# Four chained matrix products of a fused two-layer kernel written by Strassen's scheme, with two of four blocks of the gate clipped and squared on ScalarE

**Profile.** How to read it: one execution, slowest core, us unless ns; L and a number is a source line. 1 busy time by engine, 2 the same in 40 slices (tenths; PEclk the granted TensorE clock), 3 DMA queues, 4 the chain that set the end, 5 groups by cost and what they waited for, 6 DMA issues and landing times.

```text
span 1082.1 us, 16465 instructions
## 1 busy us (share of the span) xinstructions
PE 1069.4 (99%) x6624; PEld 1016.7 (94%) x6624; DVE 444.3 (41%) x786; ACT 297.4 (27%) x561; POOL 53.7 (5%) x44
## 2 busy tenths in 40 slices
PE   7999999999999999999999999999999999999998
PEld 5899999999989999999999999999999999999997
DVE  5557645444454454454444476222222212222211
ACT  4434322222222222222222344222222222222211
POOL 0101100101001111001111000000000000000000
PEclk9999999999999999999999999999999999999999
DMA  8944221212121121211220141101101010101000
GB/s 271 267 136 156 79 68 51 66 50 60 41 68 41 39 69 39 70 40 39 69 78 1 47 152 56 59 27 33 59 1 59 0 58 0 58 0 58 0 30 30
DMA packets 75468, 68.35 MB, mean 63 GB/s; under 512 B 3600, under 2 KB 60944, under 8 KB 75408
## 3 DMA queue, kind: packets, MB, share of 16 engines
q1 hardware_dynamic: 70032, 59.07, 17.8%
q10 hardware_dynamic: 5376, 8.39, 2.1%
HBM read 52.76 MB, written 14.68 MB: 62 GB/s over the span
## 4 chain that ended last, share of the span: by engine, by line
PE 97%; DMA 2%; DVE 0%; issue 0%; SPq 0%; ACT 0%
PE h_ps L435 26%; PE acc_ps L454 25%; PE h_ps L516 12%; PE attn_ps L516 12%; PE acc_ps L543 12%; PE h_ps L471 3%; PE attn_ps L384 2%; PE attn_ps L414 2%; PE attn_ps L403 2%; PE attn_ps L410 1%; DMA stage<-in_w_t 1%; DMA qkv<-in_w_t 1%; DVE slots_b L743 0%; SPq L281 0%; ACT slots_b L578 0%
## 5 line engine op out<-in xcount | busy, mean ns | idle before, releaser
L435 PE MATMUL h_ps<-x_parts,slots_a 128*128 128x384 f32 x1536 | 290.3, 338 | 2.3 <-issue 2.3
L454 PE MATMUL acc_ps<-g_parts,slots_b 128*128 128x384 f32 x1536 | 284.3, 334 | 0.0
L435 PEld LDWEIGHTS h_ps<-x_parts,slots_a 128*128 128x128 f32 x1536 | 265.4, 188 | 10.3 <-issue 6.6
L454 PEld LDWEIGHTS acc_ps<-g_parts,slots_b 128*128 128x128 f32 x1536 | 267.9, 188 | 0.0
L516 PE MATMUL h_ps<-x_parts,slots_a 128*128 128x384 f32 x768 | 144.8, 336 | 0.0
L516 PE MATMUL attn_ps<-x_parts,slots_a 128*128 128x384 f32 x768 | 143.4, 334 | 0.0
L866 DVE TENSOR_TENSOR gate<-gate,attn_ps 128x384 f32<-128x384 f32 x64 | 35.5, 554 | 259.5 <-PE attn_ps L516 259.5
L543 PE MATMUL acc_ps<-slots_b,g_parts 128*128 128x512 f32 x576 | 141.9, 393 | 0.0
L516 PEld LDWEIGHTS h_ps<-x_parts,slots_a 128*128 128x128 f32 x768 | 136.2, 188 | 4.8
L516 PEld LDWEIGHTS attn_ps<-x_parts,slots_a 128*128 128x128 f32 x768 | 134.0, 188 | 0.0
L796 DVE SCALAR_TENSOR_TENSOR gate<-gate 128x384 f32<-128x384 f32 x128 | 72.0, 562 | 137.9 <-ACT gate L594 137.8
(11 more groups left out here) (41 smaller groups left out, 465.5 us busy)
## 6 DMA issues: line engine op xcount, KB each, us to landing
qkv<-in_k SPq DMA_DIRECT2D x24, 256.0 KB, 2.6
qkv<-in_v SPq DMA_DIRECT2D x24, 256.0 KB, 3.0
qkv<-in_q_t SPq DMA_DIRECT2D x24, 256.0 KB, 3.8
k_cols<-in_k_t SPq DMA_DIRECT2D x24, 256.0 KB, 4.3
x_scratch<-attn_work ACTq DMA_DIRECT2D x8, 768.0 KB, 5.0
attn_work<-x_scratch SPq DMA_DIRECT2D x8, 768.0 KB, 4.9
out<-qkv SPq DMA_DIRECT2D x24, 256.0 KB, 2.1
stage<-in_w_out SPq DMA_DIRECT2D x19, 256.0 KB, 2.9
```

What stands on the lines that cost most here:

```text
L435: last = nc.tensor.matmul(h_ps[j % 2][:, 0:TILE], slots_a[:, j, w, kc * P:(kc + 1) * P], x_parts[:, t % 2, x, kc, :], start=(kc == 0 and ( ...
L454: last = nc.tensor.matmul(acc_ps[m][:, 0:TILE], slots_b[:, j, w, m * P:(m + 1) * P], g_parts[:, j % 2, x, :], start=(j == 0 and (w, x) == ...
```

**Old kernel.**

| | us |
|---|---|
| median of 3 runs (lowest to highest) | 1084.86 (1084.15 to 1085.02) |
| profiled execution, its own time | 1083.9 |
| span of the profile | 1082.1 |
| TensorE matmul busy | 1069.4 (99%), 6624 matmuls |
| TensorE weight load busy | 1016.7 (94%) |
| VectorE busy | 444.3 (41%) |
| ScalarE busy | 297.4 (27%) |
| GpSimd busy | 53.7 (5%) |
| granted TensorE clock | 1.00 of full speed over the span |
| moved by DMA | 68.35 MB |

**Task.**

```python
# y[t] = scale * q[t] @ state;  state = gamma * state + k[t]^T v[t]      -> x (3072, 512)
h = x @ w_in                                   # (512, 2048)
g = where(h >= 1, h, where(h <= -1, 0, (h + 1)**2 / 4))
x1 = g @ w_out                                 # (2048, 512)
out = ((x1 @ w1) * (x1 @ w2)) @ w3 @ w_out2    # (512, 1024) twice, (1024, 1024), (1024, 512)
```

**Patch.** The four products x @ w_in, g @ w_out, x1 @ [w1 w2] and p @ fold are each cut into two by two blocks and computed with seven block products in place of eight (Winograd's form: four sums of weight blocks, four of activation blocks, seven additions of results). Three matmuls with the high and low parts still stand for one product. Each product is now a phase over all tokens: 32 steps `up`, then `down` for four batches, 32 steps `up2`, then `down` again for the second layer. The gate's output and the products p go to memory between phases and are loaded again. A step of `up` has 7 products of 6 matmuls of 384 columns; an entry of `down` has 12 such matmuls, with 4 entries for each of 28 products in the first layer and 2 in the second. The sums of blocks are made on GpSimd (`unit_sums`, `x_sums`, `down_sums`, `x1_sums`), the additions of results in SBUF from copies (`snap`, on ScalarE) and PSUM (`add`, on VectorE). The gate of blocks C22 and C21 is clipped and squared by three ScalarE activations; C11 and C12 keep the VectorE operation. The order of the retention is kept, but all six chunks of a batch come before the batch's first step. No loops are left in the program. w3 @ w_out2 is still computed by itself, without the scheme.

```diff
-                for kc in range(KD):
-                    for w, x in PASSES:
-                        last = nc.tensor.matmul(h_ps[j % 2][:, 0:TILE], slots_a[:, j, w, kc * P:(kc + 1) * P],
...
+            def product(bank, unit, p, slot, starts):
+                region, op = unit_op(unit, p)
+                for kc in range(2):
+                    for w, x in PASSES:
+                        last = nc.tensor.matmul(ps[:, bank, 0:TB],
+                                                weights[:, region, op, w, kc * P:(kc + 1) * P],
+                                                x_parts[:, slot, x, kc * TB:(kc + 1) * TB],
...
+            def up(n, p):
+                b, q = divmod(n, QUADS)
+                bank_a, bank_b = up_banks(n)
+                if p == 1:
+                    if n >= 3:
+                        pe.wait_ge(gate_done[C21], n - 2)
...
+                if p == 6:
+                    pe.wait_ge(up_s1, n + 1)
+                elif p == 5:
+                    pe.wait_ge(up_added[C11], n + 1)
+                elif p == 7:
+                    pe.wait_ge(up_u2, n + 1)
+                elif p == 3:
+                    pe.wait_ge(up_z5, n + 1)
+                elif p == 4:
+                    pe.wait_ge(up_added[C22], n + 1)
+                last = product(bank_a if p in (1, 6, 7, 4) else bank_b, UP_UNIT + q, p, X_SLOT[p], p in (1, 2, 5))
+                last.then_inc(up_done[p], 1)
...
+            def down(ph, p, b, first_waits=()):
...
+                for e in range(ph.entries):
+                    x_no = ph.entry(p, b, e)
+                    slot = ph.ring[x_no % 5]
+                    pe.wait_ge(ph.lo, x_no + 1)
+                    for mp in range(2):
+                        for jj in range(2):
...
+                            for w, x in PASSES:
+                                last = nc.tensor.matmul(ps[:, lo + mp, 0:TB],
...
+            for n in range(LAST + 1):
+                b, q = divmod(n, QUADS)
+                chunk = CPB * (b + 1) + q - 1 if b < BATCH - 1 and 1 <= q <= CPB else None
+                if chunk is not None:
+                    attn_scores(chunk)
+                up(n, 6)
+                up(n, 5)
+                if n < LAST:
+                    up(n + 1, 1)
+                up(n, 7)
+                if chunk is not None:
+                    attn_out(chunk)
+                up(n, 3)
+                if n < LAST:
+                    up(n + 1, 2)
+                up(n, 4)
...
+            def relu(c, n):
...
+                nc.scalar.activation(dst, src, ACT.Relu, bias=half[:, 0:1], scale=0.5
+                                     ).then_inc(clipped[c] if c in (C22, C21) else relu_done[c], 1)
+                if c in (C22, C21):
+                    act.wait_ge(clipped[c], 2 * n + 1)
+                    nc.scalar.activation(dst, dst, ACT.Relu, bias=half[:, 1:2], scale=-1.0).then_inc(clipped[c], 1)
+                    act.wait_ge(clipped[c], 2 * n + 2)
+                    nc.scalar.activation(dst, dst, ACT.Square, bias=half[:, 1:2], scale=-1.0).then_inc(relu_done[c], 1)
...
+            def snap(c, n):
...
+                p, bank, done = {C11: (1, bank_a, up_s1), C12: (6, bank_a, up_u2), C22: (5, bank_b, up_z5)}[c]
+                act.wait_ge(up_done[p], n + 1)
+                nc.scalar.copy(g_buf[:, n % 2, c, :], ps[:, bank, 0:TB]).then_inc(done, 1)
...
+            def unit_sums(unit):
...
+                nc.gpsimd.tensor_tensor(s1, a21, a22, ALU.add).then_inc(unit_step, 1)
+                nc.gpsimd.tensor_tensor(a21, a11, a21, ALU.subtract)
+                pool.wait_ge(unit_step, steps + 1)
+                nc.gpsimd.tensor_tensor(s2, s1, a11, ALU.subtract).then_inc(unit_step, 1)
...
+            def x_sums(b):
...
+                pool.wait_ge(y_scaled, CPB * (b + 1))
+                nc.gpsimd.tensor_tensor(t1, blocks[B12], blocks[B11], ALU.subtract).then_inc(x_summed, 1)
...
+            def down_sums(ph, p, b):
...
+                    nc.gpsimd.tensor_tensor(ph.operand(p, b, e), ph.raw_of(left, b, e), ph.raw_of(right, b, e),
+                                            ALU.subtract).then_inc(ph.summed, 1)
...
+            def add(c, n):
...
+                dve.wait_ge(up_done[p], n + 1)
+                dve.wait_ge(snapped, n + 1)
+                block_ = g_buf[:, n % 2, c, :]
+                nc.vector.tensor_tensor(block_, ps[:, bank, 0:TB], block_, ALU.add).then_inc(up_added[c], 1)
...
+            def gate(c, n):
...
+                if c in (C11, C12):
+                    nc.vector.scalar_tensor_tensor(out=u, in0=u, scalar=1.0, in1=u, op0=ALU.min,
+                                                   op1=ALU.mult).then_inc(squared[c], 1)
+                    dve.wait_ge(squared[c], n + 1)
+                nc.vector.tensor_tensor(dst, u, h, ALU.max).then_inc(gate_done[c], 1)
```

More of the change, by code:

```diff
@@ L54 @@
[L54 to L71, removed]
@@ L74 @@
[L74 to L87, removed]
@@ new lines @@
+B11, B12, B21, B22 = range(4)
+PREP = [1, 2, 6, 5, 7, 3, 4]
+RAW_BLOCK = {1: B11, 2: B21, 3: B22}
+T_SLOT = {6: 0, 5: 1, 7: 2, 4: 3}
+T_ORDER = [5, 6, 7, 4]
+X_SLOT = {1: 0, 2: 1, 6: 2, 5: 3, 7: 4, 3: 5, 4: 6}
+X2_SLOT = {1: 5, 2: 2, 6: 3, 5: 4, 7: 0, 3: 1, 4: 6}
+UNIT_COLUMN = [0, 1, 4, 5, 6, 3, 2]
+DOWN = [(1, 0)]
+for _b in range(BATCH):
+    DOWN += [(p, _b) for p in (2, 5, 6, 3, 7)]
+    DOWN += [(1, _b + 1)] if _b + 1 < BATCH else []
+    DOWN += [(4, _b)]
+DOWN_NO = {key: n for n, key in enumerate(DOWN)}
@@ L118, in retention_two_layers, with sems @@
[L118 to L126, removed]
+        def sems(name, count):
+            return [sem(f"{name}{n}") for n in range(count)]
+        weights = sb("weights", 0, [P, 8, UNIT_OPS, 2, 256], F32R)
@@ L223, in out2_slot @@
[L223 to L245, removed]
@@ new lines, in _ @@
+            store_g(C12, LAST)
+            sp.wait_ge(*unit_lo(STAGED_UNIT))
+            load_raw(B12, 0)
+            store_g(C21, LAST)
+            for s in range(2):
+                for c in range(4):
+                    sp.wait_ge(g_stored[s][c], 16 * (LAST + 1) // 2)
+            load_raw(B22, 0)
+            for b in range(BATCH):
+                more = b + 1 < BATCH
+                if not more:
+                    load_unit(UP2_UNIT)
+                store_x1(C11, b)
+                if not more:
+                    load_unit(UP2_UNIT + 1)
+                    load_unit(UP2_UNIT + 2)
+                if more:
+                    load_raw(B11, b + 1)
+                else:
+                    load_x1(0)
+                    load_unit(UP2_UNIT + 3)
+                store_x1(C12, b)
+                if more:
+                    load_raw(B21, b + 1)
+                    load_raw(B12, b + 1)
+                else:
+                    load_unit(UP2_UNIT + 4)
+                store_x1(C22, b)
+                if more:
+                    load_raw(B22, b + 1)
+                else:
+                    load_unit(UP2_UNIT + 5)
+                store_x1(C21, b)
@@ new lines, in _ @@
+            load_unit(UP2_UNIT + 6)
+            load_unit(UP2_UNIT + 7)
+            load_x1(1)
+            for n in range(LAST + 1):
+                b, q = divmod(n, QUADS)
+                if b in (1, 2) and q == 1:
+                    load_x1(b + 1)
+                if LAST - 6 <= n < LAST - 2:
+                    load_unit(DOWN2_UNIT + n - (LAST - 6))
+                if n == LAST - 5:
+                    load_raw2(B11, 0)
+                if n == LAST - 4:
+                    load_raw2(B21, 0)
+                if n > 0:
+                    store_p(0, n - 1)
+                store_p(1, n)
@@ new lines, in _ @@
+            store_p(0, LAST)
+            load_raw2(B12, 0)
+            load_raw2(B22, 0)
+            for b in range(BATCH):
+                more = b + 1 < BATCH
+                store_out(C11, b)
+                if more:
+                    load_raw2(B11, b + 1)
+                store_out(C12, b)
+                if more:
+                    load_raw2(B21, b + 1)
+                    load_raw2(B12, b + 1)
+                store_out(C22, b)
+                if more:
+                    load_raw2(B22, b + 1)
+                    sp.wait_ge(dn2.c21, b + 1)
+                    sp.dma_start(out[b, C21].rearrange("p m t -> p (m t)"), dn2.out(C21)
+                                 ).then_inc(out_stored[C21], 16)
@@ L413, in attn_out @@
                     for h in range(2):
[L414 removed]
+                        last = nc.tensor.matmul(y[HD * h:HD * h + HD, a * P:(a + 1) * P],
                                                 v_dec[:, (2 * a + h) * HD:(2 * a + h + 1) * HD],
@@ new lines, in _ @@
+            for n in range(len(FOLD_HALVES)):
+                fold(n)
+                if 2 <= n < 2 + 2 * CPB:
+                    (attn_scores, attn_out)[n % 2](n // 2 - 1)
+            up(0, 1)
+            up(0, 2)
+            for n in range(LAST + 1):
+                b, q = divmod(n, QUADS)
```

(311 more changed lines are left out.)

1280 lines of the change are left out of this document (715 added, 565 removed).

**After the run.** Change in run time: +4.0%.

The changed kernel takes 1128.45 us (median; 1124.64 to 1129.03) against 1084.86: slower by 4%, ratio 1.0396 with a 95% interval of 1.0372 to 1.0419.

The account below looks back on a forecast made before the run. TensorE was taken to bound the kernel everywhere, busy 1069.4 of 1082.1 us. 1084.9 us less 123.7 us of matmuls gave 961, plus 30 us of waits and delays, less 5 us of issue waits: 986 us, range 966 to 1018.

Parts of the forecast that it names:

- about 25 us of new waits: Whole kernel: 30 us added for slips, delays and changes of phase, less 5 us of the loops' issue waits.
- The saving of matmuls: All four products: seven of eight block products remain, saving 36.3, 35.5, 36.0 and 15.9 us, together 123.7 us.
- the floor: Whole kernel: 1084.9 us less the 123.7 us of matmuls saved, 961 us.
- That the work of the other engines fits: Step of `up`: ScalarE about 5 us and VectorE 4.4 us plus the retention's fit beside TensorE's 7.9 us.
- the 2.3 us that this price gives for a sum of 768 columns: GpSimd's sums: 3.0 ns a column, 2.3 us for 768 columns, fitting beside 63 us for each batch of `down`.
- The operations of a step of `up`: Step of `up`: three copies and six activations on ScalarE, eight VectorE operations of 0.554 us, plus the retention's.
- The ring of waits in the first phase: Steps of `up`: waits with margins of two products (2.2 us); steps too long at batch changes and the end, 17 us.
- 23 us for the places where it would slip: Forecast terms: 17 us for three batch changes and the last eight steps, 6 us for the delayed first batch.
- The rival that the prediction named: All 32 steps: the ring fails, half of 9.4 us stays uncovered (150 us), about 1111 us; chance of slower 0.06.
- Changes of phase and the start: Forecast terms: 7 us for loading, summing and splitting weights at changes of phase, 6 us for the delayed first batch.
- The 5 us that the prediction took off for issue waits of the loops: Kernel's loops: a few us of issue waits would go, 5 us taken off in the sum.
- The clock was taken as full: TensorE: matmuls priced from a kernel busy 1069.4 of 1082.1 us at the full granted clock; no slowdown charged.

**Why the prediction was wrong.**

The forecast was 986 us, from 123.7 us of matmuls saved and about 25 us of new waits; the measured time is 1128.45, slower than the 1084.86 of before. The main cause is that GpSimd's new sums and VectorE's operations with two operands in SBUF hold each other up. With GpSimd's sums replaced by memsets that took as long (the long memsets below: 1.99 us for 768 columns, where a sum takes 1.87 undisturbed), so that GpSimd wrote but no longer read, the changed kernel took 1043.6 us: 85 us less, and faster than the kernel before. (This run leaves the sums out of the computation; it shows their price and is no kernel to use.)

- *The saving of matmuls was right in its mechanism and 7 us too large.* Matmuls fell from 6624 to 6144. The price of one was taken as a group's busy time by its count (0.189 us), but groups overlap where one follows the other. In the order of time of the kernel before (start us, us) a group of 12 lasts 2.24 us, and the next one starts after 2.08, 0.173 each (nine of 512 columns also take 2.08, 0.231 each):

```profile
626.10 2.24 PE L454 MATMUL acc_ps<-g_parts,slots_b 128*128 128x384 f32 x12
628.18 2.24 PE L435 MATMUL h_ps<-x_parts,slots_a 128*128 128x384 f32 x12
630.26 2.24 PE L454 MATMUL acc_ps<-g_parts,slots_b 128*128 128x384 f32 x12
```

  So the four products save about 117 us (576 at 0.173, and 17 in the last product), and the floor is 968 and not 961, an estimate as before.
- *That the work of the other engines fits was the step that failed.* VectorE's operations were priced at 0.554 us and GpSimd's at 3.0 ns a column, each by a row of the kernel before, and set side by side as if they were independent. VectorE's row is of an operation with an operand in PSUM, a kind that took 0.55 us beside GpSimd's sums as well; much of the new work has both operands in SBUF. In the changed kernel GpSimd is busy for 45% of the span and not 5%: the gate's maximum goes from 0.56 to 1.74 us beside it, a split of 768 columns from 0.95 to 2.24, and VectorE's busy time rises by 189 us over that of the run with long memsets (766.9 for 577.8).
- *GpSimd's row already showed the holding.* All 16 of its operations in the kernel before begin while VectorE splits 512 columns, with both operands in SBUF, and take 1.54 us. The same operation in the changed kernel, beside VectorE's additions from PSUM, takes 1.04 (start us, us; four lines of the kernel before, then two of the changed one):

```profile
86.80 0.69 DVE L785 TENSOR_TENSOR x_parts<-attn_work,x_parts 128x512 fp32r<-128x512 f32 x1
86.85 1.54 POOL L726 TENSOR_TENSOR attn_work<-attn_work,consts 128x512 f32<-128x512 f32 x1 [20.94 <-DVE attn_work L781]
88.22 0.59 DVE L796 SCALAR_TENSOR_TENSOR gate<-gate 128x384 f32<-128x384 f32 x1 [0.72 <-ACT gate L594]
88.36 1.35 POOL L720 TENSOR_TENSOR attn_work<-qkv,consts 128x512 f32<-128x512 f32 x1
...
237.65 1.02 DVE L1225 TENSOR_TENSOR g_buf<-ps,g_buf 128x384 f32<-128x384 f32 x2
237.70 1.04 POOL L1024 TENSOR_TENSOR state<-state,consts 128x512 f32<-128x512 f32 x1 [12.24 <-DVE state L1208]
```

  So the 2.3 us that this price gives for a sum of 768 columns came near the 2.41 measured by luck: it is the price of a held sum, and an undisturbed one takes 1.87.
- *The operations of a step of `up` were miscounted.* It has eight activations and nine operations of VectorE, by the counts of their groups over 32 steps, where the prediction took six and eight; at its own prices that is 1.7 us more in a step. It did not decide the outcome: with the long memsets the last step of a batch, which has no retention, took 7.5 us for 7.3 us of matmuls.
- The Trainium skill, page "SBUF — State Buffer", section "Who interferes with whom", states that a VectorE instruction with two SBUF inputs contends with a GpSimd instruction that reads SBUF and not with one that only writes, and that one with at most one SBUF input, outside the two-port performance modes, does not contend. The traces here agree on all three: 1.74 for 0.56 us beside sums, 0.56 us beside memsets, and 0.55 us beside sums where one operand is in PSUM.
- *The ring of waits in the first phase held only in the middle steps.* In a step of `up`, TensorE's products wait for ScalarE's copies and VectorE's additions of the products before them, a ring; the prediction charged 23 us for the places where it would slip. In the middle steps with retention it held: VectorE's scaling of y starts every 11.18 us (236.17, 247.35, 258.53), and 42 matmuls at 0.173 us and 3.7 us of retention (88 us of its matmuls for 24 chunks in the kernel before) are 10.9. But the phase took 375.5 us, where 32 such steps with 18 chunks of retention come to about 298 (an estimate at these prices), so 77 us were lost; with the long memsets it took 328. The losses lie where GpSimd's sums fall: the first steps, the changes of batch (the last step of a batch took 13.3 us, and 7.5 with the long memsets) and the last eight steps (77 us, and 64). The rival that the prediction named, a ring that fails in all 32 steps (1111 us), came near in time by luck: the ring slipped in some of the steps, for a reason that the rival did not have, and the rest was lost elsewhere.
- *Changes of phase and the start were put at 13 us and cost more.* At the end of the second phase TensorE waits for 23.4 us behind splits of weights that are needed much later; with two of five moved behind the last product alone the kernel took 1116.2 us, 12 less. With the long memsets that wait was still 18.4 us, so it is the order of the queues and GpSimd's own time more than the holding. The start of the first phase waits for 11.2 us on ScalarE, whose queue first waits for a store of w3 @ w_out2. With the holding and half of GpSimd's own time gone (memsets in pieces that took 1.06 us for 768 columns), leaving all later weights out saved 17 us (1003.1 for 1019.8). The 5 us that the prediction took off for issue waits of the loops were 2.3 in the row it named.
- *The clock was taken as full.* It fell where TensorE had stood still: in the wait of 23.4 us, which begins at 711 us, it goes to 0.50, the lower of its two levels (714 to 740 us), and from 675 to 750 us it averages 0.75. TensorE is busy for 1000.8 us, where the long memsets, with the same matmuls, show 969.6. These 31 us are part of the 85; about 53 more are time in which TensorE stands still. The clock's part was not measured by itself.
- *The gate on ScalarE helps a little.* With the gate of C22 and C21 on VectorE, like that of the other two blocks, the kernel took 1134.8 us, 6 more.

The sum as measured: a floor of 968 us, 85 for the holding, 27 for GpSimd's own time (from 1043.6 down to the 1016.5 us of a run with one short memset of 0.74 us for each sum of 768 columns), and 48 for the start, the order of the queues and the rest, which no run here takes apart in full.

**What to carry to other kernels.**

A row's duration holds only for the neighbours it was measured beside: before pricing moved work by a row, look at what the other engines did while that row ran. A row can also hold a meeting already: look there for two durations of one operation. Putting elementwise sums with SBUF operands on GpSimd next to a VectorE that combines SBUF tensors costs both. VectorE operations with one operand in PSUM kept their time here; moving the sums to another engine or another time suggests itself, but no run here tried it. In queues served in order, work for the next phase belongs behind the last work that this phase waits for; here that was worth 12 us at one place.

**What the runs showed of the hardware.**

A VectorE operation whose two operands are the same SBUF tile (the minimum and product, in0 and in1 both `u_buf`) was held like one with two tiles: 0.55 us alone, 2.20 beside a GpSimd split at 210.94 us in the changed kernel, and 1.31 on average over the 14 that GpSimd worked beside throughout. Both engines were held: GpSimd's product of 512 columns took 1.54 us where it began within a VectorE split of SBUF tensors, and 1.04 beside VectorE's additions from PSUM. GpSimd's memset of 768 columns took 0.74 us against 1.87 for a sum, and pieces of 64 columns, 152 ns each, overlapped: 1152 of them took 101.6 us, one every 88 ns.
